# Finer unit sizes for TensorE in two mixture-of-experts stages, one body for the other engines

**Trace summary.** One profiled execution on the slowest core, in us unless ns is written; L12 is line 12 of the kernel. 1 busy time (PEld: TensorE's weight loads), 2 busy tenths in 40 slices (PEclk: granted clock), 3 DMA queues, 4 the chain that ended last, 5 costly groups with the idle time before them and its releaser, 6 DMA issues.

```text
span 664.4 us, 15670 instructions
## 1 busy us (share of the span) xinstructions
PE 623.4 (94%) x4965; PEld 585.3 (88%) x4966; DVE 433.3 (65%) x959; ACT 311.7 (47%) x522; POOL 171.2 (26%) x204
## 2 busy tenths in 40 slices
PE   7999999999459999999999999994899999999996
PEld 6788888888359999999999999994899999999996
DVE  6887998998548484655565675744465556447742
ACT  3677677766223444343434444431553535436640
POOL 8312225334610023314131405053111010111111
PEclk9999999999669999999999999997899999999999
DMA  9999967751337072735252544611476455465610
GB/s 154 135 206 185 212 127 158 149 109 57 121 101 260 3 273 66 249 109 203 88 204 84 220 158 144 225 36 66 148 265 225 140 195 167 140 236 179 206 36 25
DMA packets 144186, 100.69 MB, mean 152 GB/s; under 512 B 106287, under 2 KB 135066, under 8 KB 144144
## 3 DMA queue, kind: packets, MB, share of 16 engines
q1 hardware_dynamic: 136976, 87.42, 49.0%
q0 software_dynamic: 7168, 12.73, 5.3%
HBM read 79.46 MB, written 30.08 MB: 165 GB/s over the span
## 4 chain that ended last, share of the span: by engine, by line
PE 80%; DVE 8%; issue 6%; POOL 4%; DMA 1%; ACT 1%; SPq 1%; POOLq 0%; DVEq 0%
PE bank_a L1042 8%; PE bank_a L1043 7%; PE bank_a L1044 7%; PE banks_y L1053 4%; PE banks_y L1051 4%; PE banks_y L1052 4%; PE bank_b L1042 3%; PE bank_b L1044 2%; PE bank_b L1043 2%; PE bank_b L828 2%; PE banks_y L898 2%; PE banks_y L906 2%; PE banks_s L1064 2%; PE banks_s L885 2%; PE bank_b L1051 2%
## 5 line engine op out<-in xcount | busy, mean ns | idle before, releaser
L1492 DVE TENSOR_TENSOR w_lo<-raw_w,w_hi 128x768 fp32r<-128x768 f32 x128 | 115.1, 952 | 33.3 <-ACT w_hi L1184 33.2
L1184 ACT ACTIVATE w_hi<-raw_w 128x768 fp32r<-128x768 f32 x128 | 99.1, 835 | 10.0 <-issue 10.0
L1042 PE MATMUL bank_a<-x_hi,w_hi 128*128 128x384 f32 (+2 forms) x288 | 97.7, 339 | 1.2 <-DVE x_lo L1850 0.7
L1043 PE MATMUL bank_a<-x_lo,w_hi 128*128 128x384 f32 (+2 forms) x288 | 95.5, 332 | 0.0
L1044 PE MATMUL bank_a<-x_hi,w_lo 128*128 128x384 f32 (+2 forms) x288 | 95.5, 331 | 0.0
L719 POOL DMA_INDIRECT sorted_rows<-row_send,slot_idx x32 | 34.0, 1061 | 202.7 <-DVE slot_idx L1839 195.3
L729 POOL DMA_INDIRECT out<-row_send,out_idx x24 | 23.9, 997 | 170.9 <-DVE row_send L1906 155.5
L1042 PEld LDWEIGHTS bank_a<-x_hi,w_hi 128*128 128x128 f32 x288 | 54.4, 189 | 5.9 <-issue 4.1
L1390 ACT ACTIVATE h_hi<-bank_a 128x384 fp32r<-128x384 f32 (+1 forms) x48 | 21.6, 450 | 73.0 <-PE bank_a L1044 73.0
L1043 PEld LDWEIGHTS bank_a<-x_lo,w_hi 128*128 128x128 f32 x288 | 54.4, 189 | 0.6
L1044 PEld LDWEIGHTS bank_a<-x_hi,w_lo 128*128 128x128 f32 x288 | 54.3, 188 | 0.7
(11 more groups left out here) (290 smaller groups left out, 1517.8 us busy)
## 6 DMA issues: line engine op xcount, KB each, us to landing
raw_w<-in_moe_w SPq DMA_DIRECT2D x30, 1536.0 KB
sorted_rows<-pad_row SPq DMA_DIRECT2D x8, 582.0 KB
raw_f<-in_f_logit SPq DMA_DIRECT2D x32, 144.0 KB
raw_k<-in_k SPq DMA_DIRECT2D x32, 144.0 KB, 3.7
raw_q<-in_q SPq DMA_DIRECT2D x32, 144.0 KB, 4.0
raw_v<-in_v SPq DMA_DIRECT2D x32, 144.0 KB, 3.5
xs<-sorted_rows SPq DMA_DIRECT2D x11, 388.0 KB, 4.4
xs<-sorted_rows SPq DMA_DIRECT2D x16, 194.0 KB, 3.2
```

Source lines behind the costliest of these rows:

```text
L1042: pe.matmul(bank, hi, x_hi[:, kd, 0:size], start=(kd == 0), stop=False)
L1043: pe.matmul(bank, hi, x_lo[:, kd, 0:size], start=False, stop=False)
L1184: act.activation(w_hi[:, sl, :], raw_w[:, sl, :], ACT.Copy).then_inc(w_split_hi, 1)
L1492: dve.tensor_tensor(w_lo[:, sl, :], raw_w[:, sl, :], w_hi[:, sl, :].bitcast(F32), ALU.subtract).then_inc(w_split_lo, 1)
```

**Starting point.**

- measured, median of 3: 666.64 us
- profiled execution, its span: 664.4 us
- TensorE busy: 623.4 us (94%)
- VectorE busy: 433.3 us (65%)
- ScalarE busy: 311.7 us (47%)
- GpSimd busy: 171.2 us (26%)
- chain that ended last, TensorE's share: 80%

**Task.**

```
# q, k, v, f_logit: (4, 8, 768, 48); N = 3072 tokens, D = 384, E = 8 experts, F = 1024
f = sigmoid(f_logit)
for t in range(S):                       # gated linear attention
    state = f[t] * state + outer(k[t], v[t]);  y[t] = q[t] @ state
x = y as (N, D)
# first mixture: each token to one expert
e = argmax(xn @ en.T / tau);  x = gate * (relu(x @ w1[e]) @ w2[e])
# second mixture: tokens with x @ w_skip <= 0 pass through
e = argmax(x @ w_gate);  out = x + gate * (relu(x @ w1[e]) @ w2[e])
```

**Patch.** The plan counts in steps of 32 rows. Stage 1 has sizes 384, 416 and 448, stage 2 has 256, 288, 320, 352 and 384. Only TensorE has a body for each size, chosen by a row of Ifs within a loop over an expert's units; in stage 2 the bodies hold the expansion only, and one contraction serves all, with its third block of 128 under an If. ScalarE, VectorE and SyncE always work on the full 448 or 384 columns, in a first-unit body and a loop for later ones. An expert's odd-sized unit comes last. SyncE asks for all of the first unit's rows ahead of the loop over the experts, the transposes of the third block wait for a semaphore of their own, the padding of a region is one block longer, and the plan has more VectorE steps.

```diff
-    SIZES = ((SMALL, LARGE), (2 * P, 3 * P))
+    SIZES = ((3 * P, 3 * P + GRAIN, LARGE), (2 * P, 2 * P + GRAIN, 2 * P + 2 * GRAIN, 2 * P + 3 * GRAIN, 3 * P))
+    PAD_BLOCKS = (4, 3)
...
+        def over_experts(engine, m, first_unit, later_unit):
+            most = N // SIZES[m][-1]
+            engine.wait_ge(plan_ready[m], 1)
+            with engine.Fori(0, E) as e:
+                both, u0, units, larges = packed_plan(engine, m, e + 1)
+                units = in_range(units, 1, most + 1)
+                first_unit(e, u0, units)
+                settle(engine)
+                with engine.If(units > 1):
+                    with engine.Fori(1, units) as j:
+                        later_unit(e, u0 + j, j, units)
+                        settle(engine)
+                    settle(engine)
+                settle(engine)
...
+        def sized_units(engine, m, sized, rest, before_units):
+            *sizes, large_size = SIZES[m]
+            most = N // large_size
+            with engine.Fori(0, E + 1) as e:
+                both, u0, units, larges = packed_plan(engine, m, e)
+                with engine.If(units > 0):
+                    with engine.Fori(0, in_range(units, 1, most + 1)) as j:
+                        for i, size in enumerate(sizes):
+                            settle(engine)
+                            with engine.If(((both >> i) & 1) + j > larges):
+                                sized(e, u0 + j, size)
+                                settle(engine)
+                        settle(engine)
+                        with engine.If(larges > j):
+                            sized(e, u0 + j, large_size)
+                            settle(engine)
+                        rest(e, u0 + j, (both & 1) + j, larges)
+                        settle(engine)
+                    settle(engine)
...
-                sp.dma_start(xs[:, 0:2, :], rows_at(0, 2)).then_inc(f["xs_first"], 16)
...
+                load_rows(0)
...
-                    with sp.If(u < 1):
-                        if size == SIZES[1][0]:
-                            sp.sem_inc(f["xs_second"], 16)
-                        else:
-                            sp.dma_start(xs[:, 2:3, :], rows_at(2 * P, 1)).then_inc(f["xs_second"], 16)
...
+                def expand_rows(e, u, size, s=s):
+                    wait_split(pe, e + E, 1)
+                    for kf in range(KF):
+                        if kf >= 3:
+                            pe.wait_ge(s["h_lo"], KF * u + kf - 2)
+                        expand_mixed(size, kf, u)
+                def contract_unit(e, u, two_slots, larges, s=s):
...
+                    with pe.If(two_slots > larges):
+                        pe.sem_inc(s["y_third"], 1)
+                    with pe.If(larges >= two_slots):
+                        for kf in range(KF):
+                            ins = contract_rows(2, kf)
+                        ins.then_inc(s["y_third"], 1)
+                        settle(pe)
...
-                        act.activation(h_hi[:, kf, 0:size], ps_h[kf % 3][:, 0:size], ACT.Relu).then_inc(s["h_hi"], 1)
+                        act.activation(h_hi[:, kf, :], ps_h[kf % 3][:, 0:LARGE], ACT.Relu).then_inc(s["h_hi"], 1)
```

More of the change, by code:

```diff
@@ L31 @@
 HB = 64
+GRAIN_BITS = 5
+GRAIN = 2 ** GRAIN_BITS
+QUOTIENT_BITS = 12
 BIG = float(2 ** 20)
@@ L35 @@
 TINY = 1e-30
-PACK_BITS = 5
+PACK_BITS = 12
+UNITS_AT, LARGES_AT, FIELD = 8, 4, 15
 PACK = 2 ** PACK_BITS
@@ L262, in gla_moe_program @@
             "xs_first", "xs_second", "xt", "x_hi", "x_lo", "h", "h_hi", "h_lo", "y", "row", "residual",
-            "y_copied", "turned", "kept")} for m in range(2)]
+            "y_copied", "turned", "kept", "y_third")} for m in range(2)]
         turned_at_start = MIXED_SLOTS
@@ L286, in in_range, with packed_plan @@
             return nc.s_assert_within(value, low, high, skip_runtime_bounds_check_because="made so by the plan")
[L288 to L302, removed]
-                    settle(engine)
-                with engine.If(larges > 0):
-                    with engine.Fori(0, larges) as j:
-                        unit(e, u0 + small + j, large_size, j, small, larges)
-                        settle(engine)
-                if before_units is not None:
+        def packed_plan(engine, m, entry):
+            both = engine.value_load(plan[m][0:1, 2, bass.ds(entry, 1)], min_val=0, max_val=PACK * (N // SIZES[m][-1] + E + 1))
+            return both, both >> PACK_BITS, (both >> UNITS_AT) & FIELD, (both >> LARGES_AT) & FIELD
@@ L309, in over_experts, with if_last @@
                     settle(engine)
-                    with engine.If(e < 1):
-                        before_units()
-                        settle(engine)
                 settle(engine)
-        def in_first(engine, m, size, j, small, body):
-            if size == SIZES[m][0]:
+                with engine.If(e < 1):
+                    before_units()
+                    settle(engine)
+                settle(engine)
+        def if_last(engine, units, body):
+            settle(engine)
+            with engine.If(units < 2):
@@ new lines, in load_mixed, with rows_free @@
+                    def load_mixed(first_row):
+                        sp.dma_start(xs[:, 0:2, :], rows_at(first_row, 2)).then_inc(f["xs_first"], 16)
+                        sp.dma_start(xs[:, 2:3, :], rows_at(first_row + 2 * P, 1)).then_inc(f["xs_second"], 16)
+                        sp.dma_start(xs_more[0:HB, :], sorted_rows[0][bass.ds(first_row + SMALL, HB), :]).then_inc(f["xs_second"], 16)
+                    load_mixed(0)
+                    def rows_free(u):
+                        sp.wait_ge(f["turned"], MIXED_SLOTS * u + turned_at_start)
+                        settle(sp)
+                        sp.wait_ge(f["kept"], u + 1)
+                        settle(sp)
@@ L508, in second_weights, with first_mixed @@
+                    def first_mixed(e, u, units):
+                        settle(sp)
+                        with sp.If(e > 0):
+                            sp.wait_ge(pads_in[0], 16 * (e + 1))
+                            settle(sp)
+                            rows_free(u)
+                            load_mixed(e * REG)
                             wait_split(sp, e, 2)
@@ L510, in second_weights, with later_mixed @@
                             load_w2(0, e)
[L512 to L515, removed]
                             settle(sp)
-                            with sp.If(e < E - 1):
-                                pad(within(e + 1, 1, E - 1))
+                        sp.wait_ge(f["turned"], MIXED_SLOTS * u + MIXED_SLOTS + turned_at_start)
+                        settle(sp)
+                        with sp.If(e < E - 1):
+                            pad(within(e + 1, 1, E - 1))
                             wait_split(sp, e + 1, 1)
                             settle(sp)
[L521 to L524, removed]
+                            load_w1(0, within(e + 1, 1, E - 1))
                             settle(sp)
-                        in_first(sp, 0, size, j, small, weights_of_expert)
-                    over_experts(sp, 0, mixed)
+                    def later_mixed(e, u, j, units):
+                        settle(sp)
+                        rows_free(u)
+                        load_mixed(in_range(e * REG + j * LARGE, 0, (E - 1) * REG + N))
+                    over_experts(sp, 0, first_mixed, later_mixed)
+                    wait_split(sp, E, 1)
+                    settle(sp)
+                    load_w1(1, 0)
                     last = total_units(sp, 0)
@@ L534, in _ @@
                     settle(sp)
-                    load_mixed(SMALL, 0)
+                    load_mixed(0)
                     wait_split(sp, E, 2)
+                    settle(sp)
                     load_w2(1, 0)
@@ L556, in unit_rows, with first_rows @@
+                load_rows(0)
+                def first_rows(e, u, units, f=f):
                     we = e + E
-                    def pads_there():
+                    settle(sp)
+                    with sp.If(e > 0):
                         sp.wait_ge(pads_in[1], 16 * (e + 1))
                         settle(sp)
-                    settle(sp)
-                    with sp.If(u > 0):
-                        in_first(sp, 1, size, j, small, pads_there)
                         sp.wait_ge(f["residual"], u + 1)
@@ L566, in unit_rows @@
                         settle(sp)
[L567 removed]
+                        load_rows(e * REG)
+                        wait_split(sp, we, 2)
                         settle(sp)
[L569 to L574 removed]
@@ L576, in weights_of_next @@
[L576 to L581, removed]
-                        settle(sp)
-                        with sp.If(e < E - 1):
-                            e_next = within(e + 1, 1, E - 1)
-                            wait_split(sp, we + 1, 1)
-                            settle(sp)
-                            load_w1(1, e_next)
```

(139 more changed lines are left out.)

117 lines of the change are left out of this document (44 added, 73 removed).

**Outcome.** The edit cost 8.3% of the run time.

The changed kernel took 720.68 us (median of 4, 719.28 to 723.28) against 666.2 us before (median of 4); the ratio is 1.083 (1.080 to 1.086).

A forecast was written before the change was run, and what follows sets the result against it. The prediction took TensorE to bound the kernel from 197 us on. Its terms, 666.6 - 4.2 - 9 - 1.5 + 1.5 + 4, came to 657 us; it forecast 656 us, range 647 to 665 us.

The forecast's parts named there:

- What bounds the kernel: From 197 us on: TensorE bounds the kernel, busy for all of each unit; ScalarE and VectorE have room for added columns.
- Columns: TensorE's matmuls in both stages: fewer rows save 4.2 us in stage 1 and 9 us in stage 2.
- Between the stages: TensorE's 2.59 us wait for SyncE between stages: asking for the rows earlier gives back 1 to 2 us.
- the plan's added steps: Ten short VectorE steps in the two plans, costing about 1.5 us.
- Borders: TensorE at unit borders: three to five skipped bodies cost 0.2 to 0.4 us in each of 16 units, about 4 us.
- The other side: Each skipped body empties TensorE's queue for about half a microsecond, giving back 30 us or so, to 680 us; slower 0.07.

**Why the prediction was wrong.**

The main cause is control flow on TensorE, the engine that was almost never idle: in each unit it now passes Ifs for the sizes that are not run, and each costs 0.73 us in which no matmul starts, once the queued ones are used up. Cut back to two sizes a stage, the changed kernel took 691.1 us. Adding 32 never-taken Ifs with empty bodies to it raised it to 736.9 us; giving TensorE its old loop instead, with all else kept, lowered it to 673.5 us (669.4 to 680.9), against 665.0 us before.

- **What bounds the kernel: right.** Before as after, both stages are bound by TensorE's instruction stream. Full width on VectorE and ScalarE cost nothing in stage 1: with TensorE's old loop that stage took 257.3 us, as before.
- **Columns: the mechanism right, the size near.** Two of three large units of stage 1 did fall to 416 rows; that was a guess that came true. Stage 2 gave seven steps of 32, where 8.75 were assumed: 7.4 us at 1.06 us a step, not 9. Against the kernel whose Ifs and bodies are all there but whose plan picks only the old sizes (739.4 us), the finer sizes gave 18.7 us. In the two stages that kernel has 1.4 us more of idle time and 41.0 us of matmuls at half the clock against 29.5, which is 5 to 6 us; 11 to 12 us are left for the columns, against 11.6 by this count.
- **Between the stages: near nothing.** The prediction took the gain of 1 to 2 us from earlier loads to be eaten by the plan's added steps. From TensorE's first ranking matmul behind stage 1 to the first expanding matmul of stage 2 it is 16.95 us, against 17.35 us before: the wait of 2.59 us for SyncE is gone, that for the plan grew from 6.26 to 7.00 us, and one of 1.28 us for VectorE's low part of the rows is new.
- **Borders: the step that failed.** The prediction put 0.2 to 0.4 us on a unit, 4 us in all, read off a first matmul of 0.56 us where later ones took 0.28. That matmul, at 471.70 us, is the first of stage 2 and ran at a granted clock of 0.50; its length says nothing of branches. Measured are gaps of 0.5 to 3.4 us at 16 places and 8.07 and 10.25 us at two, 48.2 us in all. What was missed is a reserve and that it was spent. TensorE's control instructions run ahead of its matmuls: at the borders looked at, in every kernel here, they began 2.9 to 3.5 us before the last matmul of the old unit started, with 17 matmuls still to start. Before the change they took 3.2 us at a border between two units of 384 rows, so nothing was left, and the new unit's first matmul was already about 0.1 us late. In the changed kernel they took 6.4 us at such a border, and the gap is 3.1 us; with two sizes a stage they took 4.15 us, and the gap is 0.9 us.
- **The first passage.** Two of the gaps, 8.07 and 10.25 us, came the first time that a stage's bodies were jumped over. The trace shows two packets of instructions of 16 KB in the gap of 10.25 us, in the midst of a weight load, and two in that of 8.07 us, with nothing else moved by DMA. Four compare-and-jumps in or just ahead of these two gaps took 3.1 to 5.0 us each, where nearly all others that jump take 0.20 to 0.25. With only the old sizes picked, the gap in stage 2 was 1.97 us with the bodies emptied and 9.13 us with them put back. The Trainium skill says (Runtime: NRT & Kernel Launch, Instruction fetch mechanics) that a taken branch to a target outside the loaded window has to fetch the target's page by DMA before execution goes on, in blocks of 16 KiB. The packets and the first gaps agree; later gaps, in which no such packet was moved, were no longer with full bodies than with empty ones (3.09 us both), so that rule explains the two long gaps and not the others. The kernel with emptied bodies shows that such a fetch does not need a full body: it had two later ones, in stage 1, with gaps of 4.77 and 6.63 us, which with the bodies put back were 1.69 and 2.86 us.
- **The clock: left out of the sum.** In or shortly behind a gap the granted clock fell to 0.50 of full speed, 1.2 GHz, for stretches such as 234.0 to 238.1 and 555.8 to 559.2 us; the eight stretches in the two stages last 29.5 us together and cost about half of it, up to 14.7 us. The prediction had no term for it. (The two stages grew by 54.7 us: 47.8 of idle time, 14.7 of clock, 3.9 not taken apart, less 11.6 for columns.)
- **The other side: named, under-weighted.** The prediction's strongest counter was half a microsecond a skipped body, 680 us in all, and gave slower a chance of 0.07. The mechanism was the one that came. Its four or five skipped bodies a unit were too many for stage 1, where a unit passes two, and too low a price for each: 48 Ifs passed at 0.73 us are 35 us, and the first passages and the clock came on top. The terms of the prediction add up to 657 us; for the 656 us that it forecast it gives no reason.

What stays open: 1.5 us of TensorE's busy time in stage 2 with its old loop, where the new wait for the third block and the full width both still stand; the 3.9 us of busy time that the clock does not explain; and why, with emptied bodies, instructions were fetched again at two later borders.

**What to carry to other kernels.**

On an engine that is almost never idle, count the control instructions between its last instruction of one unit and its first of the next: here a register step took about 0.1 us, a compare with a jump 0.27 and a semaphore step 0.15. Then set their sum against what the engine still has queued, about 3 us here. A size chosen by a row of Ifs paid 0.73 us per If, while 32 columns less gave 1.06 us a unit in stage 2 and 2.1 in stage 1. Finer sizes need a choice whose cost does not grow with their number, or fewer sizes. A border without idle time in the trace is no proof of room: look at how far its first instruction starts behind the last one. And a gap of a few microseconds can take a stretch at half the clock with it.

**What the runs showed that was not expected.**

- An If that is never entered cost TensorE 0.73 us with a condition of a shift, an "and" and a sum, and 0.43 us with a plain comparison, the same for an empty body as for one of 72 matmuls. The Trainium skill (Advanced Engine Details and Errata, Control Flow Timing) lists about 108 ns for a compare-and-branch; an If as this kernel writes it, with its semaphore step, measured four times that, and in the traces the compare-and-branch alone lasts 0.20 to 0.25 us in nearly all places where it jumps and 0.07 to 0.09 us where it does not.
- The profile named VectorE's weight split (4.49 us at the first border of the kernel with two sizes) or its low part of h (1.95 us at 651.27 us after) as releaser of some gaps. At the first, TensorE's control instructions ran up to 0.06 us ahead of the matmul, one of them a compare-and-jump of 3.6 us; and the gap ahead of the contraction shrank from 1.9 to 0.93 us when only TensorE's conditions were made plain.
- Ifs with nothing in them made a slower kernel than the whole change did: 736.9 us against 720.7 us.
